# The first chunk's attention taken two heads at a time, with its splits in other slots, loads from two queues, and the first two products begun on three of four tiles

### What does this kernel compute?

```python
B, H, S, D = 2, 8, 768, 64          # batches, heads, positions, head width
scores = q @ k.T / sqrt(D)
keep = (key < 4) | ((0 <= query - key) & (query - key < 128))
a = exp(scores - max);  a = a / (a.sum() + 1e-9)
x = (a @ v)  as  [B * S, H * D] = [1536, 512]
h = x @ w_in                        # 512 -> 2048
x = (h * sigmoid(1.702 * h)) @ w_out
out = (sigmoid(x @ w_gate) * (x @ w_val)) @ w_out2     # 512 -> 1536 -> 512
```

### Which lines change?

The first chunk's attention goes by pairs of units, in 19 slots (`EARLY_SLOTS`) for 16 pairs. In slot m, PE scores units 2m and 2m+1, with two fillers before and two after the transposes of pair m-2, and weighs pair m-3. DVE masks unit 2m, guards and inverts pair m-1 in one instruction each, masks 2m+1, scales pair m-1 (now a `tensor_tensor` with the inverse broadcast, one instruction for 2 x 4 and one for 2 x 256 columns), writes `pt_lo` of pair m-2 in one instruction, and x of a group that was weighed in the slot before. ACT writes `pt_hi` of a pair in one instruction. The splits of q and k lie in odd slots, those of x and v in even ones, the weights' in slots 4, 8 and 12. `probs`, `probs_n`, `pt_hi` and `pt_lo` have four slots; the sinks' transposes have a PSUM bank of their own.

At the start the first two halves of k are loaded from ACT's queue, those of q from SP's. DVE rounds the first k while ACT rounds the first q. POOL takes the low parts of the second half and of the first v. The k sinks and the v sinks have semaphores of their own; the v sinks are split in DVE's slot 1 and waited for where they are first used.

At the end, all four products of step 0 and of step 1 are done ahead of the main loop, first for columns 0 to 383 (three tiles, `whole`), once those tiles' x is there, then for columns 384 to 511 (`rest`). Three of the eight `whole` products lie in slots 16 to 18. The fillers of slots 16 to 18 and the two runs of six go. The main loop's step 0 no longer runs `hidden(1)`. The attention of later chunks keeps its order, with four buffers instead of three or two.

```diff
+PAIRS = CHUNK_UNITS // 2
+DIVIDE_LAG, T_LAG_EARLY, W_LAG_EARLY = 1, 2, 3
+EARLY_SLOTS = PAIRS + W_LAG_EARLY
+EARLY_WEIGHTS = (4, 8, 12)
+READY_TILES = CH // P - 1
+def pair_at(m, lag):
+    return m - lag if 0 <= m - lag < PAIRS else None
+def group_weighed_in(m):
+    p = pair_at(m, W_LAG_EARLY)
+    return p // 2 if p is not None and p % 2 == 1 else None
+def half_tile_scored_next(m):
+    return (m + 3) // 2 if m % 2 == 1 and m < PAIRS else None
...
-        probs = sb("probs", [P, 3, KC])
-        total = sb("total", [P, 3])
-        guarded = sb("guarded", [P, 2])
-        inverse = sb("inverse", [P, 2])
-        probs_n = sb("probs_n", [P, 3, 2 * P])
+        probs = sb("probs", [P, 4, KC])
+        total = sb("total", [P, 4])
+        guarded = sb("guarded", [P, 4])
+        inverse = sb("inverse", [P, 4])
+        probs_n = sb("probs_n", [P, 4, 2 * P])
         probs_sink = sb("probs_sink", [P, 2, GROUP * NS])
-        pt_hi = sb("pt_hi", [P, 2, 2 * P], F32R)
-        pt_lo = sb("pt_lo", [P, 2, 2 * P], F32R)
+        pt_hi = sb("pt_hi", [P, 4, 2 * P], F32R)
+        pt_lo = sb("pt_lo", [P, 4, 2 * P], F32R)
...
+        EARLY_S_BANKS, EARLY_T_BANKS, EARLY_O_BANKS, EARLY_SINK_BANK = [5, 0], [6, 1], [O_BANK, 2], 4
...
+        def load_first_half(eng, raw, source, half):
+            for copy in range(2):
+                eng.dma_start(raw[copy * D:copy * D + D, half * GROUP:half * GROUP + GROUP, :],
+                              source[0, :, half * GROUP * P:half * GROUP * P + GROUP * P].rearrange("d (h s) -> d h s", h=GROUP)
+                              ).then_inc(qk_loaded[half], 16)
...
-            load_qk(0)
-            load_sinks(0)
-            load_qk(1)
+            load_first_half(sp, q_raw, q_t, 0)
+            load_k_sinks(0)
+            load_first_half(sp, q_raw, q_t, 1)
             load_v(0)
+            load_v_sinks(0)
             load_weights(0)
...
+            qk_low_parts(1)
+            for m in range(EARLY_SLOTS):
+                if half_tile_scored_next(m) is not None:
+                    qk_low_parts(half_tile_scored_next(m))
+                if m % 2 == 0:
+                    v_low_parts(m // 2)
+                if m in EARLY_WEIGHTS:
+                    weights_low(EARLY_WEIGHTS.index(m))
...
+            def pair_transposed_high(p):
+                at = 2 * p % 4
+                act.wait_ge(transposed, 2 * p + 2)
+                wait_from(act, weighted, 2 * p - 2)
+                if p % 2 == 1:
+                    sinks_high(p // 2, EARLY_SINK_BANK)
+                act.activation(pt_hi[:, at:at + 2, :], ps[:, EARLY_T_BANKS[p % 2], :].rearrange("k (u q) -> k u q", u=2),
+                               ACT.Copy).then_inc(pt_hi_ready, 2)
...
+            for half in range(2):
+                load_first_half(act, k_raw, k_t, half)
+            act.wait_ge(qk_loaded[0], 64)
+            act.activation(q_hl[:, 0:GROUP, :], q_raw[:, 0:GROUP, :], ACT.Copy).then_inc(qk_high, 1)
+            act.wait_ge(qk_high, 2)
+            qk_high_parts(1)
             act.wait_ge(blanks_ready, 1)
-            for n in range(early.slots):
-                if early.at(n, early.split_lag) is not None:
-                    transposed_high(n - early.split_lag)
-                if early.group_ending(n) is not None:
-                    x_high(early.group_ending(n))
-                if n < early.units:
-                    exponentiate(n)
-                queries_and_keys, values = early.splits(n)
-                if queries_and_keys:
-                    qk_high_parts(queries_and_keys)
-                if values:
-                    v_high_part(values)
-                if n in EARLY_WEIGHTS:
-                    weights_high(EARLY_WEIGHTS.index(n))
+            for m in range(EARLY_SLOTS):
+                if pair_at(m, T_LAG_EARLY) is not None:
+                    pair_transposed_high(m - T_LAG_EARLY)
+                if m < PAIRS:
+                    exponentiate(2 * m)
+                    exponentiate(2 * m + 1)
+                if half_tile_scored_next(m) is not None:
+                    qk_high_parts(half_tile_scored_next(m))
+                if group_weighed_in(m) is not None:
+                    x_high(group_weighed_in(m))
+                if m % 2 == 0:
+                    v_high_part(m // 2)
+                if m in EARLY_WEIGHTS:
+                    weights_high(EARLY_WEIGHTS.index(m))
...
+            def pair_pt_low(p):
+                at = 2 * p % 4
+                dve.wait_ge(pt_hi_ready, 2 * p + 2)
+                if p % 2 == 1:
+                    sinks_low(p // 2, ps[0:GROUP * NS, EARLY_SINK_BANK, 0:P])
+                dve.tensor_tensor(pt_lo[:, at:at + 2, :], ps[:, EARLY_T_BANKS[p % 2], :].rearrange("k (u q) -> k u q", u=2),
+                                  pt_hi[:, at:at + 2, :].bitcast(F32), ALU.subtract).then_inc(pt_ready, 2)
+            def guard(u, units):
+                dve.wait_ge(exponents, u + units)
+                dve.tensor_scalar(guarded[:, u % 4:u % 4 + units], total[:, u % 4:u % 4 + units], 1e-9, None,
+                                  ALU.add).then_inc(softmax_steps, units)
+            def invert(u, units):
+                dve.wait_ge(softmax_steps, u + units)
+                wait_from(dve, normalised, u + units - 4)
+                dve.reciprocal(inverse[:, u % 4:u % 4 + units], guarded[:, u % 4:u % 4 + units]).then_inc(inverted, units)
...
+            def normalise_pair(p):
+                at, g = 2 * p % 4, p // 2
+                by = inverse[:, at:at + 2].unsqueeze(2)
+                sinks = probs_sink[:, g % 2, p % 2 * 2 * NS:p % 2 * 2 * NS + 2 * NS].rearrange("q (u s) -> q u s", u=2)
+                dve.wait_ge(inverted, 2 * p + 2)
+                wait_from(dve, transposed, 2 * p - 2)
+                dve.tensor_tensor(sinks, probs[:, at:at + 2, 2 * P:KC], by.broadcast_to([P, 2, NS]), ALU.mult)
+                dve.tensor_tensor(probs_n[:, at:at + 2, :], probs[:, at:at + 2, 0:2 * P], by.broadcast_to([P, 2, 2 * P]),
+                                  ALU.mult).then_inc(normalised, 2)
...
+            heads = slice(0, GROUP)
+            dve.wait_ge(qk_loaded[0], 64)
+            dve.tensor_copy(k_hi[:, heads, 0:P], k_raw[:, heads, :]).then_inc(qk_high, 1)
+            dve.wait_ge(qk_high, 2)
+            dve.tensor_tensor(k_lo[:, heads, 0:P], k_raw[:, heads, :], k_hi[:, heads, 0:P].bitcast(F32), ALU.subtract).then_inc(qk_low, 1)
+            dve.tensor_tensor(q_hl[D:P, heads, :], q_raw[D:P, heads, :], q_hl[D:P, heads, :].bitcast(F32), ALU.subtract).then_inc(qk_low, 1)
+            k_sinks(0)
+            dve.wait_ge(masks_ready, 1)
+            for m in range(EARLY_SLOTS + 1):
+                divided, split = pair_at(m, DIVIDE_LAG), pair_at(m, T_LAG_EARLY)
+                if m < PAIRS:
+                    dve.wait_ge(scored, 2 * m + 1)
+                    wait_from(dve, exponents, 2 * m - 1)
+                    mask_and_max(2 * m)
+                if divided is not None:
+                    guard(2 * divided, 2)
+                    invert(2 * divided, 2)
+                if m < PAIRS:
+                    dve.wait_ge(scored, 2 * m + 2)
+                    wait_from(dve, exponents, 2 * m)
+                    mask_and_max(2 * m + 1)
+                if divided is not None:
+                    normalise_pair(divided)
+                if split is not None:
+                    pair_pt_low(split)
+                if m > 0 and group_weighed_in(m - 1) is not None:
+                    x_low(group_weighed_in(m - 1))
+                if m == 1:
                     v_sinks(0)
...
+            def transpose_pair(p):
+                bank, at = EARLY_T_BANKS[p % 2], 2 * p % 4
+                pe.wait_ge(normalised, 2 * p + 2)
+                wait_from(pe, pt_ready, 2 * p - 2)
+                if p % 2 == 1:
+                    pe.transpose(ps[0:GROUP * NS, EARLY_SINK_BANK, 0:P], probs_sink[:, p // 2 % 2, :], ident[:, :])
+                for block in range(4):
+                    last = pe.transpose(ps[:, bank, block * P:block * P + P], probs_n[:, at + block // 2, block % 2 * P:block % 2 * P + P], ident[:, :])
+                last.then_inc(transposed, 2)
...
+            def early_hidden(step, k, to):
+                if k == 0 and to.start == 0:
+                    pe.wait_ge(w_ready, W_PARTS * (step + 1))
+                last = product(H_BANKS[step], lambda w: w[:, step, k * P:k * P + P], x_hi[:, k, to], x_lo[:, k, to],
+                               k == 0 and to.start == 0, k == KT - 1 and to.stop == CH, to)
+                if k == KT - 1 and to.stop == CH:
+                    last.then_inc(hidden_done, 1)
...
+            whole, rest = slice(0, READY_TILES * P), slice(READY_TILES * P, CH)
+            for m in range(EARLY_SLOTS):
+                if m < PAIRS:
+                    score(2 * m)
+                    score(2 * m + 1)
+                    keep_clock(2, IDLE_BANK)
+                if m == PAIRS:
```

(60 more changed lines are left out.)

157 lines of the change are left out of this document (40 added, 117 removed).

### What does the profiler show before the change?

How to read it: one execution, slowest core, us unless ns; L and a number is a source line. 1 busy time by engine, 2 the same in 40 slices (tenths; PEclk the granted TensorE clock), 3 DMA queues, 4 the chain that set the end, 5 groups by cost and what they waited for, 6 DMA issues and landing times.

```text
span 713.6 us, 10667 instructions
## 1 busy us (share of the span) xinstructions
PE 687.4 (96%) x3632; PEld 562.0 (79%) x3632; DVE 278.1 (39%) x820; ACT 397.4 (56%) x855; POOL 354.7 (50%) x419
## 2 busy tenths in 40 slices
PE   6777999999999999999999999999999999999998
PEld 5556788888788888788888788888878888788886
DVE  6888434344444333343443433333232222311112
ACT  4787466667665666466676666565444444433321
POOL 2574245555455545266565655464335445544530
PEclk9999999999999999999999999999999999999999
DMA  6322332343433223143325323311132233233001
GB/s 199 137 75 75 114 113 100 101 144 126 141 116 108 89 73 104 60 148 129 99 98 177 125 82 134 119 60 36 60 141 90 91 126 138 103 110 114 0 1 59
DMA packets 23798, 73.41 MB, mean 103 GB/s; under 512 B 3616, under 2 KB 3616, under 8 KB 23744
## 3 DMA queue, kind: packets, MB, share of 16 engines
q1 hardware_dynamic: 23744, 72.73, 30.9%
HBM read 69.57 MB, written 3.15 MB: 102 GB/s over the span
## 4 chain that ended last, share of the span: by engine, by line
PE 88%; ACT 4%; DVE 3%; issue 2%; SPq 1%; DMA 0%; ACTq 0%; DVEq 0%
PE ps L781 22%; PE ps L782 21%; PE ps L783 21%; PE ps L847 5%; PE ps L848 5%; PE ps L849 5%; PE ps L768 1%; PE ps L766 1%; PE ps L767 1%; PE ps L751 1%; PE ps L738 1%; PE ps L752 1%; PE ps L739 1%; ACT probs L434 1%; DVE probs_n L605 1%
## 5 line engine op out<-in xcount | busy, mean ns | idle before, releaser
L379 POOL TENSOR_TENSOR w_lo<-w_raw,w_hi 128x256 fp32r<-128x256 f32 (+1 forms) x336 | 277.4, 857 | 270.7 <-ACT w_hi L428 270.7
L781 PE MATMUL ps<-x_hi,w_hi 128*128 128x512 f32 x480 | 195.6, 407 | 1.2 <-issue 0.9
L782 PE MATMUL ps<-x_lo,w_hi 128*128 128x512 f32 x480 | 188.2, 392 | 0.0
L783 PE MATMUL ps<-x_hi,w_lo 128*128 128x512 f32 x480 | 187.6, 391 | 0.0
L428 ACT ACTIVATE w_hi<-w_raw 128x1024 fp32r<-128x1024 f32 (+1 forms) x84 | 104.3, 1242 | 42.5 <-PE ps L849 25.9
L621 DVE SCALAR_TENSOR_TENSOR ps<-squashed,ps 128x512 f32<-128x512 f32 x84 | 58.2, 692 | 151.2 <-PE ps L783 88.5
L452 ACT ACTIVATE g_hi<-ps 128x512 fp32r<-128x512 f32 x84 | 50.1, 597 | 110.9 <-DVE ps L621 110.9
L783 PEld LDWEIGHTS ps<-x_hi,w_lo 128*128 128x128 f32 x480 | 90.2, 188 | 20.0
L781 PEld LDWEIGHTS ps<-x_hi,w_hi 128*128 128x128 f32 x480 | 90.2, 188 | 15.8 <-issue 1.7
L782 PEld LDWEIGHTS ps<-x_lo,w_hi 128*128 128x128 f32 x480 | 90.6, 189 | 12.8
L626 DVE TENSOR_TENSOR g_lo<-ps,g_hi 128x512 fp32r<-128x512 f32 x84 | 58.0, 691 | 49.5 <-ACT g_hi L452 49.3
(11 more groups left out here) (75 smaller groups left out, 1006.3 us busy)
## 6 DMA issues: line engine op xcount, KB each, us to landing
w_raw<-in_w SPq DMA_DIRECT2D x36, 768.0 KB, 4.3
w_raw<-in_w SPq DMA_DIRECT2D x48, 512.0 KB, 3.3
q_raw<-in_q_t SPq DMA_DIRECT2D x48, 128.0 KB, 3.7
k_raw<-in_k_t SPq DMA_DIRECT2D x48, 128.0 KB, 3.6
v_raw<-in_v_t SPq DMA_DIRECT2D x12, 256.0 KB, 3.7
out_x<-out_sb SPq DMA_DIRECT2D x12, 256.0 KB, 2.2
v_sink_raw<-in_v_sink SPq DMA_DIRECT2D x2, 160.0 KB, 2.9
k_sink_raw<-in_k_sink SPq DMA_DIRECT2D x4, 8.0 KB, 2.2
```

The source lines that it names most:

```text
L379: pool.tensor_tensor(w_lo[:, slot, at:at + part], w_raw[:, slot, at:at + part], w_hi[:, slot, at:at + part].bitcast(F32), ALU.subtract).th ...
L781: pe.matmul(ps[:, bank, :], hi, act_hi, start=first, stop=False)
L782: pe.matmul(ps[:, bank, :], hi, act_lo, start=False, stop=False)
L783: return pe.matmul(ps[:, bank, :], lo, act_hi, start=False, stop=last)
```

### How long did it take before?

| | |
|---|---|
| three runs | 716.92, 715.59, 716.38 us; median 716.38 |
| the profiled execution | 715.4 us, its span 713.6 us |
| granted PE clock over the span | 0.997 of full |
| PE busy | 687.4 us, 96% of the span, 3632 matmuls |
| ACT, POOL, DVE busy | 397.4 (56%), 354.7 (50%), 278.1 us (39%) |
| loads and stores | 73.4 MB, 103 GB/s on average |

### Did it help?

The edit saved 1.0% of the run time.

Four runs took 707.38 to 710.90 us, median **709.52**, against 716.31 before; the ratio is 0.9895 (95% interval 0.9869 to 0.9920). The profiled execution took 709.95 us with a span of 708.2, that is 5.4 less than before. 13.3 were forecast, for the span as for the median.

What follows compares the result with a forecast made beforehand. Up to 89.8 us no engine was full and handovers set the pace; after that PE was the bound. Gains of 3.2 (start), 7.8 (loop) and 2.3 (tail) sum to 13.3 us, giving a median of 703.1, range 697.0 to 711.0.

Steps and rivals of the forecast that it cites:

- the forecast's own case: Whole kernel: start, loop and tail gains sum to 13.3 us, median 703.1, own range 699 to 707; chance 0.64.
- rivals 1 and 2: Loop's old pace stays, 710.9, chance 0.10; PE's clock falls in the tail, 704.9 to 711, chance 0.15.
- Rival 2: Tail: without fillers PE's clock falls; 704.9 for one stretch, 711 over all PE's tail work; chance 0.15.
- From `down1(0)` on PE is still full, so the change is worth what it takes before: Main part after 89.8 us: PE's own work, left alone except hidden(1) done earlier; gain 0.
- Start, 3.2: Up to unit 4's mask: 16.3 us becomes 13.1, gain 3.2 us.
- guard and inverse, adjacent now, 0.32 (two at 0.16): Loop, DVE's slot: guard and inverse of a pair space 0.32 us, within a loop sum of 41.1.
- Conflict and lateness: Loop: scaling blocked by POOL, 4.5 us, and late `pt_hi` in slots with weights, 2.1, added to 41.1.
- a stall of 0 to 2 us once: Loads: weights 1 to 3 go ahead of q and k of half 4; counted only in the range.
- Tail, 2.3: From unit 31's mask end (T) to `down1(0)`: T + 15.7 against 18.0 us, gain 2.3.
- rival 5: Tail: early products bring nothing, as the tail's waits eat them; 705.4, no chance given.
- The signs that I named for being wrong: Slot over 4 us; tail clock below 1.0 over 3 us; q/k load ending DVE/ACT idle; new PE waits after `down1(0)`.
- The slower rival: Loop: scaling waits for whole POOL operations; slower above 19.9 us blocked, 1.4 a pair; bound 728; chance 0.03.

Runs made afterwards that it cites:

- e12: Changed kernel with one-column guards, the reordered tail with its fillers, and the other order of SP's loads: 699.68 us, ratio 0.9758.
- e10: Changed kernel with only SP's load order altered, q and k of the fifth half tile before the weights of step 1: 706.98 us, ratio 0.9856.
- e1: Changed kernel with each two-column guard issued as two one-column ones, first group: 703.63 us, ratio 0.9788.
- e11: Changed kernel with one-column guards alone, run again beside the unaltered changed kernel on the same chip: 703.79 us, ratio 0.9820.
- e5: Changed kernel with one-column guards, each unit scaled by two tensor_scalars that also write an unused sum: 705.48 us, ratio 0.9847.
- e6: Changed kernel with one-column guards and the old scaling, two plain tensor_scalars a unit: 709.06 us, ratio 0.9901.
- e2: Changed kernel with filler matmuls in PE's three waits of the tail: 706.93 us, ratio 0.9838.
- e4: Changed kernel with all first loads of q and k from SP's queue again: 711.01 us, ratio 0.9898.
- e7: Changed kernel with one-column guards and fillers in the tail's three waits: 703.80 us, ratio 0.9821.
- e9: The changed kernel unaltered, run again in the third group: 708.22 us, ratio 0.9884.
- e3: Changed kernel with the first chunk's old end: no early products, fillers back, hidden(1) in the main loop: 709.47 us, ratio 0.9878.
- e8: Changed kernel with one-column guards, PE's tail reordered along its chain, and fillers in the tail: 702.17 us, ratio 0.9799.

### Why was the prediction right, and where it was not?

The direction was right and 709.5 lies in the range of 697 to 711, but it is outside the 699 to 707 given for the forecast's own case, and half of the 13.3 us did not come. That it lies in the range is in part luck. The range was drawn for rivals 1 and 2. Rival 2 took 3.0 us of it; the rest went to a term that is in neither, the guard, and other terms that came out smaller hid part of that. By the profiled execution only 5.4 of 13.3 came; the median stands 0.4 below that execution here, where the sum had put it 1.0 above. By its own steps:

**"From `down1(0)` on PE is still full, so the change is worth what it takes before"**: right. PE's waits after 100 us are the old ones (1.4 us on `g_lo`). What was lost there, 2.1, is 1.6 of low clock right at `down1(0)` and 0.5 not accounted for.

**Start, 3.2; measured 2.3.** First mask at 8.67 (8.65 said), fillers first, the second queue worth nothing to it: right. Unit 4's mask at 14.05 instead of 13.1: the first guard alone took 1.16 us, behind POOL's split of half 1.

**Loop, "guard and inverse, adjacent now, 0.32 (two at 0.16)": this is the step that failed.** I priced the two-column guard by a row of one column, which no POOL operation had ever stopped. 14 of them took 8.6 us over units 4 to 31, 6.4 more than in my sum. Other terms came out smaller and hid 4.6 of that, which is luck. Conflict and lateness, 4.5 + 2.1 forecast, were 6.5 - 14 x 0.16 = 4.3 on the sinks' scaling. `pt_lo` and the scaling space 0.60 each, not 0.69, so 2.3 less over 26 of them. 41.1 + 6.4 + 4.3 - 2.3 = 49.5 against 50.0 measured. That DVE would be the bound, with the handovers no longer so, was right: e12 and e10 show DVE's time and the loop's going down together, and in e1 and e11, with a wait for k, over half of it counts. I had named the conflict for the scaling and cited the rule for it, but did not ask which other instruction of the change it applies to. The row of the kernel before that I took as agreeing with the rule on two SBUF inputs (L603) is of a `tensor_scalar`, the guard's own kind, so it already showed that kind held up.

The Trainium skill, SBUF — State Buffer, "Who interferes with whom", names `tensor_scalar` among those that take the pair shared with GpSimd when in a two-port mode, except in the form that also writes its accumulator. The trace agrees on both: 519 ns median against a free 160 for the two-column guard, and 30 sinks' scalings within 210 to 218 ns in e5. VectorE: DVE Perf Modes, "What auto-detection actually checks", gives as condition of that mode that a single source and the destination lie in SBUF with outermost non-unit dims both even or equal; as I read it, one column has no such dim, and 32 of 32 were free in e1. The rule that I cited against `tensor_tensor` was no reason against the change: 512 columns took 0.68 us in one instruction, 256 took 0.34 in each plain `tensor_scalar` of e6 that nothing held up, and e6 is 5 us slower in the loop.

**Loads, "a stall of 0 to 2 us once"**: the mechanism was right. It was 1.6 us in this profile and up to 4.4 in others with the same order of loads, so the size was too small.

**Tail, 2.3; measured 0.4.** T + 17.6 instead of T + 15.7. The chain as drawn held to T + 4.5: `x` of group 5 at T + 2.5 (2.7 said), `pt_hi` of pair 14 done at T + 4.5 (4.5). Then rival 2 came true: the clock was 0.51 from 67.9 to 71.4, over weighing, product and transposes, so that `pt_hi` of pair 15 was done at T + 8.6 (7.1), and again 0.50 on `down1(0)`. e2 prices both, at 1.4 and 1.6 us, and the other profiles bear it out. The tail is 17.6 to 18.0 us in the six with this order of PE in which the clock fell in it (the changed kernel, e1, e4, e5, e10, e11), and 16.2 to 16.3 in the four in which it did not (e2, e6, e7, e9). From `down1(0)` to the last matmul it is 622.0 and 622.2 us in the two with a fall there (e10, the changed kernel), 620.1 to 620.8 in all others. I gave the rival 0.15 as if it stood against the forecast; it came on top of it.

The other 0.5 us of the tail's miss are small pieces of PE's own order: at full clock (e9) the weighing of pair 15 starts at T + 8.3 (8.1), the `whole` products end at T + 12.0 (11.6), and `down1(0)` starts at T + 16.2. Pair 15's guard and sinks' scaling met POOL once more (0.83 and 1.06 us), but not on this path: in e7 the guards took 0.21 us together and the scaling 0.50, and the tail is 16.2 as well.

**Early products**: the forecast gave the tail 2.3 us, and rival 5 nothing. e3's time bears out rival 5. By the profiles the old end has a tail of 17.0 us, partly at a low clock; the early products have 16.2 at full clock and 17.6, with 1.6 more behind it, where the clock falls: the little that they give the fall takes back. e8 shows that another order gives 2.0 more. In the changed order transposes(14) stand behind a wait for x that they don't need, and step 0's last columns behind all of step 1's `whole` products; e8 moved both at once, so what each costs is not shown.

**The signs that I named for being wrong**: three of four came. A slot took over 4 us four times of 13 (up to 4.8), the clock was below 1.0 in the tail for 3.5 us, and a load of k ended an idle time of ACT in the loop. Odd slots are longer than even ones by 0.7 us instead of 1.1.

The slower rival asked for 1.4 us of blocked time a pair. 8.0 + 5.2 us over 16 pairs are 0.8: more than half of the way, by an instruction that I had not counted.

### What carries over to other kernels?

When an instruction gets wider, ask whether it also changes its kind: an elementwise DVE operation on two columns in SBUF took up to 1.2 us beside GpSimd where that on one column took 0.15 each time, so price it from a row of its own shape and look at the maximum of a line beside its median. Where one engine holds up another, fewer and wider instructions can lose less (here 5 us in the loop), even if the wide form is the slower one. A product done early gained little here, where it stands in its engine's order ahead of the chain that ends the stage: look first at what that chain waits for.

### What did the runs show of the hardware that I had not expected?

The `tensor_scalar` with an unused sum was never held up by POOL (e5), at 213 ns for 4 columns and 476 for 256, and each has a reading of 83 ns behind it. PE's clock fell to half in one profile of the changed kernel and not in the other, at the same place, after PE had stood idle for the same time (from 63.96 to 66.61 in the first). With fillers in the tail it did not fall there, in all four profiles that have them (e2, e7, e8, e12). A fall in the tail cost 1.4 us and one at `down1(0)` 1.6. In e1 the clock was 0.57 between 32 and 36 us, after PE had stood idle from 29.8 to 31.9 behind the late load of k; what that cost isn't separated, as DVE was busy for 3.55 of these 4 us.
